# The first expert's opening tile, closed at the ninth token tile and worked out inside the end of attention

**Trace summary.** How to read it: one execution, slowest core, us unless ns; L and a number is a source line. 1 busy time by engine, 2 the same in 40 slices (tenths; PEclk the granted TensorE clock), 3 DMA queues, 4 the chain that set the end, 5 groups by cost and what they waited for, 6 DMA issues and landing times.

```text
span 645.8 us, 17139 instructions
## 1 busy us (share of the span) xinstructions
PE 625.2 (97%) x6460; PEld 545.5 (84%) x6460; DVE 395.9 (61%) x1070; ACT 321.2 (50%) x674; POOL 90.8 (14%) x160
## 2 busy tenths in 40 slices
PE   7799997899999999999999999999999999999997
PEld 6688885777788788988888898888888988888886
DVE  3688888211111224877777689777776888777753
ACT  4799994211112224645555557555555574444433
POOL 5323554511111111000000004000000040000000
PEclk8999999899999999999999999999999999999999
DMA  9877869899997866213222116222222242222002
GB/s 155 177 172 175 196 177 356 274 328 351 306 321 252 308 212 190 83 40 91 88 77 72 61 49 213 73 79 83 80 67 63 65 163 67 68 73 74 16 0 98
DMA packets 114899, 93.56 MB, mean 145 GB/s; under 512 B 63660, under 2 KB 90800, under 8 KB 114832
## 3 DMA queue, kind: packets, MB, share of 16 engines
q1 hardware_dynamic: 105152, 79.00, 42.3%
q0 software_dynamic: 3648, 11.00, 4.5%
q10 hardware_dynamic: 6032, 2.68, 1.8%
HBM read 80.08 MB, written 12.97 MB: 144 GB/s over the span
## 4 chain that ended last, share of the span: by engine, by line
PE 87%; DMA 9%; issue 1%; SPq 1%; ACT 1%; ACTq 1%; DVE 0%; DVEq 0%
PE bank L1098 31%; PE av L1040 28%; PE bank L999 7%; PE av L1011 7%; DMA xin<-x_rows 4%; PE bank L810 3%; PE bank L870 2%; PE av L854 2%; PE bank L795 2%; DMA w1s<-in_moe_w 2%; DMA w2s<-in_moe_w 2%; PE av L978 1%; PE bank L900 1%; PE av L1027 1%; DMA qraw<-in_q 1%
## 5 line engine op out<-in xcount | busy, mean ns | idle before, releaser
L1098 PE MATMUL bank<-o_hi,g_lo 128*128 128x512 f32 x288 | 114.0, 396 | 0.0
L1098 PE MATMUL bank<-o_hi,g_hi 128*128 128x512 f32 x288 | 113.9, 395 | 0.0
L1098 PE MATMUL bank<-o_lo,g_hi 128*128 128x512 f32 x288 | 113.5, 394 | 0.0
L1040 PE MATMUL av<-xc_hi,w_hi 128*128 128x384 f32 x344 | 89.5, 341 | 0.0
L1040 PE MATMUL av<-xc_hi,w_lo 128*128 128x384 f32 x344 | 88.3, 337 | 0.0
L1040 PE MATMUL av<-xc_lo,w_hi 128*128 128x384 f32 x344 | 88.2, 337 | 0.0
L1779 DVE TENSOR_TENSOR g_lo<-act,g_hi 128x384 fp32r<-128x384 f32 x96 | 53.4, 556 | 43.6 <-ACT g_hi L1343 40.4
L1343 ACT CAST g_hi<-act 128x384 fp32r<-128x384 f32 x96 | 49.4, 515 | 51.5 <-DVE act L1772 49.4
L1040 PEld LDWEIGHTS av<-xc_hi,w_hi 128*128 128x128 f32 x344 | 63.0, 188 | 13.2 <-DVE act L1772 0.9
L999 PEld LDWEIGHTS bank<-xeT,w1s 128*64 128x64 f32 x2176 | 68.1, 140 | 6.0 <-issue 3.7
L1333 ACT ACTIVATE rel<-hq,half 128x384 f32<-128x384 f32 x60 | 37.0, 617 | 70.4 <-DVE hq L1765 70.4
(11 more groups left out here) (182 smaller groups left out, 907.8 us busy)
## 6 DMA issues: line engine op xcount, KB each, us to landing
w1s<-in_moe_w SPq DMA_DIRECT2D x32, 512.0 KB
w2s<-in_moe_w SPq DMA_DIRECT2D x32, 512.0 KB
wor<-in_moe_w_out SPq DMA_DIRECT2D x24, 512.0 KB, 3.6
wir<-in_moe_w_in SPq DMA_DIRECT2D x24, 256.0 KB, 4.2
wir<-in_moe_w_in SPq DMA_DIRECT2D x48, 128.0 KB, 4.1
qraw<-in_q SPq DMA_DIRECT2D x36, 128.0 KB
vnow<-in_v SPq DMA_DIRECT2D x36, 128.0 KB, 3.6
kraw<-in_k SPq DMA_DIRECT2D x34, 128.0 KB
```

The lines of the kernel that those rows point to most:

```text
L1040: last = pe.matmul(into[:, 0:GN], a[it % 2][:, W_AT[w], c, :], b[:, X_AT[x], c, :], start=(n == 0 and fresh), stop=(n == 3 * XQ * len(pair ...
L1098: last = pe.matmul(bank[tile][:, :], a[c][:, i * P:(i + 1) * P], b[it % 2][:, units(it)[c], :], start=(p == 0 and c in (0, 2) and n == 0), ...
```

**Starting point.**

| | before |
|---|---|
| median of 3 runs (lowest, highest) | 650.91 us (647.05, 652.53) |
| the profiled execution, its span | 647.51 us, 645.8 us |
| TensorE busy | 625.2 us (97%) |
| VectorE busy | 395.9 us (61%) |
| ScalarE busy | 321.2 us (50%) |
| GpSimd busy | 90.8 us (14%) |
| first expert product (L999) | 2176 matmuls, 68.6 us |
| second expert product (L1011) | 544 matmuls, 62.5 us |
| moved by DMA | 93.56 MB, 145 GB/s over the span |

**Computes.**

```python
rel = pos[:, None] - pos[None, :]
scores = np.where((rel >= 0) & (rel < 64), scale * q @ k.T, -1e9)
x = softmax(scores) @ v                       # 2304 tokens x 512

do_compute = x @ w_skip > 0
xc = x[do_compute]
logits = xc @ w_gate                          # 8 experts
e_idx = np.argmax(logits, axis=1)
gate_w = softmax(logits)[arange, e_idx]
for e in range(8):
    mask = e_idx == e
    h = np.maximum(xc[mask] @ w1[e], 0.0)     # 512 -> 1024
    y[mask] = gate_w[mask, None] * (h @ w2[e])  # 1024 -> 512
out[do_compute] = xc + y

h = out @ w_in                                # 512 -> 2048
return (h * np.clip(h + 3.0, 0.0, 6.0) / 6.0) @ w_out
```

**Patch.** Every expert region grows by a tile. When the ninth token tile has been ranked, VectorE rounds the first expert's count up to 64 rows if it is below (`close_opening`; the rows left open hold zeroes written at the start), and ranks of later tokens go on from there. SyncE waits for the first nine scatters alone, loads the opening rows before `w2`, and TensorE and ScalarE work the opening tile out between the last logits and ranks; most empty matmuls there are taken out. The first expert has at least 3 tiles. ScalarE loads the second tile's rows ahead of the loop.

```diff
-    R = N + 2 * ET
+    R = N + 3 * ET
...
             load_w1(sp, 0)
-            load_w2(sp, 0)
...
             sp.sem_inc(s_ready, RD0)
-            later = not_full(sp, 0)
             sp.wait_ge(s_scatw, 16 * NTW)
-            sp.wait_ge(s_ready, later)
-            fixed(sp)
             load_rows(sp, slice(R0, R0 + ET))
+            load_w2(sp, 0)
...
-            then(pool.memset(least[:, 0:1], 2.0))
+            then(pool.memset(least[:, 0:1], 3.0))
...
+                if T == 3:
+                    pool.wait_ge(s_const, 1)
+                    pool.dma_start(x_rows[R0:R0 + ET, :], zrow[:, :, :].rearrange("p h c -> p (h c)")).then_inc(s_open, 16)
+                if T == 10:
+                    pool.wait_ge(s_open, 16)
...
             transpose_xs(NT - 1)
-            idle_turns(4)
-            logits(NT - 1)
-            idle_turns(2)
-            transpose_lg(NT - 1)
-            idle_turns(12)
-            ranks(NG - 1)
...
+            pe.wait_ge(s_xin, 32)
+            transpose_x()
+            logits(NT - 1)
+            wait_w1(pe, 0)
+            pe.wait_ge(s_xetc, 1)
+            first_product(0, 0, first_bank(0))
+            transpose_lg(NT - 1)
+            first_product(0, 1, first_bank(0)).then_inc(s_h, 1)
+            for m in range(1, FC // 2):
+                first_product(0, 2 * m, first_bank(m))
+                first_product(0, 2 * m + 1, first_bank(m)).then_inc(s_h, 1)
+            ranks(NG - 1)
+            wait_w2(pe, 0)
+            for f in range(FC):
+                if f % 2 == 0:
+                    pe.wait_ge(s_hc, f // 2 + HC0 + 1)
+                last = second_of_expert(0, f)
+            last.then_inc(s_y, 1)
             pe.wait_ge(s_rkc, NG)
-            pe.wait_ge(s_xin, 32)
+            pe.wait_ge(s_xin, 2 * 32)
             transpose_x()
...
             take_xs(NT - 1)
-            take_logits(NT - 1)
-            weigh(NG - 1)
...
+            sc.wait_ge(s_xet, 1 + XT0)
+            take_xe()
+            take_logits(NT - 1)
+            relu_of_tile(HB0, 0, first_bank(0))
+            weigh(NG - 1)
+            for m in range(1, FC // 2):
+                relu_of_tile(HB0, m, first_bank(m))
...
-            later = not_full(sc, 1)
-            sc.wait_ge(s_xet, 1 + XT0)
-            take_xe()
+            later = not_full(sc)
             sc.wait_ge(s_scats, 16 * (NTS - NTW))
+            sc.wait_ge(s_ready, later + 1)
+            fixed(sc)
+            sc.wait_ge(s_xmid, 1 + XM0)
+            load_rows(sc, slice(R0 + ET, R0 + 2 * ET))
             sc.wait_ge(s_tbl, 1)
             bounds = first_bounds(sc)
+            sc.wait_ge(s_xet, 2 + XT0)
+            take_xe()
...
+            def close_opening(G):
+
+                dve.wait_ge(s_rkc, G)
+                then(dve.scalar_tensor_tensor(out=gap[:, :], in0=cb[:, G, 0:1], scalar=float(R0 + ET), in1=cb[:, G, 0:1],
+                                              op0=ALU.max, op1=ALU.subtract))
+                then(dve.tensor_scalar(cb[:, G, 0:1], cb[:, G, 0:1], float(R0 + ET), 0.0, ALU.max, ALU.add))
...
             take_logits(NT - 2)
+            dve.wait_ge(s_xin, 32)
+            dve.tensor_copy(xmid[:, :], xin[:, :]).then_inc(s_xmid, 1)
```

More of the change, by code:

```diff
@@ L46, in attention_moe_mlp_kernel @@
     ET = W
-    R = N + 2 * ET
+    R = N + 3 * ET
     R0 = N + ET
     NC = NE + 1
-    TMAX = N // ET + NE
+    TMAX = N // ET + NE + 1
     NEG = 1.0e9
@@ L196, in attention_moe_mlp_kernel @@
         full = sb("full", [P, 1])
-        whole = sb("whole", [P, 2], i32)
+        whole = sb("whole", [P, 1], i32)
+        gap = sb("gap", [P, 1])
+        pgap = sb("pgap", [P, GT])
         bank = [ctx.enter_context(nc.psum_tensor(f"bank{i}", [P, 512], fp32)) for i in range(6)]
@@ L253, in attention_moe_mlp_kernel @@
         s_pad0 = sem("s_pad0")
+        s_open = sem("s_open")
         s_padp = sem("s_padp")
@@ L353, in lg_bank, with first_bank @@
             return bank[7] if T < NT - 4 else bank[2 + T % 2]
+        def first_bank(m):
+            return (bank[1], bank[4], bank[0], bank[5])[m]
         def xs_bank(T):
@@ L529, in load_rows, with not_full @@
                 eng.dma_start(xin[h * ET:(h + 1) * ET, :], x_rows[row, h * HW:(h + 1) * HW]).then_inc(s_xin, 16)
-        def not_full(eng, n):
-            eng.wait_ge(s_whole, n + 1)
-            return eng.value_load(whole[0:1, n:n + 1], min_val=RD0 + 1 - TMAX, max_val=RD0 + 1)
+        def not_full(eng):
+            eng.wait_ge(s_whole, 1)
+            return eng.value_load(whole[0:1, 0:1], min_val=RD0 + 1 - TMAX, max_val=RD0 + 1)
         @block.sync
@@ L979, in transpose_x, with first_product, second_of_expert @@
                 last.then_inc(s_xet, 1)
+            def first_product(e, f, into):
+                for c in range(DC):
+                    for x in range(2):
+                        cols = f * P + x * W
+                        last = pe.matmul(into[x * W:(x + 1) * W, (f % 2) * ET:(f % 2 + 1) * ET],
+                                         w1s[e % 3][:, c, cols:cols + W],
+                                         xeT[:, c % 2, c // 2, :], start=(c == 0), stop=(c == DC - 1))
+                return last
+            def second_of_expert(e, f):
+                for x in range(2):
+                    last = pe.matmul(bank[6][x * ET:(x + 1) * ET, 0:DH], hT[:, f, :],
+                                     w2s[e % 3][:, f, x * DH:(x + 1) * DH],
+                                     start=(f == 0), stop=(f == FC - 1))
+                return last
+            pe.wait_ge(s_xin, 32)
[16 more added lines that the diff above has]
+            last.then_inc(s_y, 1)
             pe.wait_ge(s_rkc, NG)
-            pe.wait_ge(s_xin, 32)
+            pe.wait_ge(s_xin, 2 * 32)
             transpose_x()
@@ L986, in _ @@
             for e, first, end in expert_tiles(pe, bounds):
-                wait_w1(pe, e)
-                fixed(pe)
+                if e:
+                    wait_w1(pe, e)
+                    fixed(pe)
+                else:
+                    first = 1
                 with pe.Fori(0, end - first) as t:
@@ L994, in _ @@
                         pe.wait_ge(s_hc, g * (FC // 2) + m - 4 + HC0 + 1)
[L995 to L1002, removed]
+                        first_product(e, 2 * m, bank[m % 4])
+                        first_product(e, 2 * m + 1, bank[m % 4]).then_inc(s_h, 1)
                     pe.wait_ge(s_xin, g * 32 + 64)
                     transpose_x()
-                    wait_w2(pe, e)
+                    if e:
+                        wait_w2(pe, e)
                     pe.wait_ge(s_yc, g + YC0)
@@ L1009, in _ @@
                             pe.wait_ge(s_hc, g * (FC // 2) + f // 2 + HC0 + 1)
[L1010 to L1013, removed]
+                        last = second_of_expert(e, f)
                     last.then_inc(s_y, 1)
@@ L1209, in _, with relu_of_tile @@
             take_xs(NT - 1)
-            take_logits(NT - 1)
-            weigh(NG - 1)
             def take_xe():
                 sc.copy(xeT[:, :, :, :].rearrange("p c h s -> p (c h s)"), bank[7][:, 0:DH]).then_inc(s_xetc, 1)
+            def relu_of_tile(h, m, into):
+                sc.wait_ge(s_h, h + m + 1)
+                sc.activation(hT[:, 2 * m:2 * m + 2, :], into[:, 0:2 * ET].rearrange("p (f s) -> p f s", f=2),
+                              ACT.Relu).then_inc(s_hc, 1)
+            sc.wait_ge(s_xet, 1 + XT0)
[5 more added lines that the diff above has]
+                relu_of_tile(HB0, m, first_bank(m))
             def w_high(it):
@@ L1239, in o_high @@
                         wor[it % 2][:, :, :].rearrange("p u n -> p (u n)")).then_inc(s_ohi, 1)
-            later = not_full(sc, 1)
-            sc.wait_ge(s_xet, 1 + XT0)
-            take_xe()
+            later = not_full(sc)
             sc.wait_ge(s_scats, 16 * (NTS - NTW))
+            sc.wait_ge(s_ready, later + 1)
+            fixed(sc)
+            sc.wait_ge(s_xmid, 1 + XM0)
+            load_rows(sc, slice(R0 + ET, R0 + 2 * ET))
             sc.wait_ge(s_tbl, 1)
             bounds = first_bounds(sc)
+            sc.wait_ge(s_xet, 2 + XT0)
+            take_xe()
             def tile_ahead_of(g):
                 for m in range(FC // 2):
-                    sc.wait_ge(s_h, g * (FC // 2) - FC // 2 + HB0 + m + 1)
-                    sc.activation(hT[:, 2 * m:2 * m + 2, :], bank[m % 4][:, 0:2 * ET].rearrange("p (f s) -> p f s", f=2),
-                                  ACT.Relu).then_inc(s_hc, 1)
+                    relu_of_tile(g * (FC // 2) - FC // 2 + HB0, m, bank[m % 4])
                 sc.wait_ge(s_xet, g + 1 + XT0)
@@ L1259, in _ @@
                 if e == 0:
-                    with sc.Fori(0, end - 1) as t:
-                        sc.wait_ge(s_ready, t + later + 1)
+                    with sc.Fori(0, end - 2) as t:
+                        sc.wait_ge(s_ready, t + later + 2)
                         fixed(sc)
-                        sc.wait_ge(s_xmid, t + 1 + XM0)
```

(38 more changed lines are left out.)

**Effect.** The edit cost 0.86% of the run time.

The changed kernel takes 656.38 us (median of 26 runs, 650.05 to 661.62) against 649.72 us before (26 runs, 647.05 to 655.36). The ratio, which compares fast runs with fast runs, is 1.0086, 95% interval 1.0066 to 1.0106: slower, by a little under 1%. The prediction was 647.6 us, with a range up to 652.0.

A forecast was written before the change was run, and what follows sets the result against it. It took the kernel to be bound by latencies where the change acts, and behind them by TensorE. Second tile sooner -3.8 us, lasting store loss +0.5, sum -3.3 us: predicted 647.6 us, range 643.0 to 652.0.

The forecast's parts named there:

- the forecast saving: Whole kernel: second tile's start 3.8 us sooner, less 0.5 us of lasting loss, so -3.3 us.
- The kernel is bound by latencies here.: Where the change acts, around the opening tile: bound by latencies, and behind them by TensorE.
- The second tile's first product starts 3.8 us sooner.: TensorE after the opening tile: second tile's first product near 120.4 us instead of 124.21, lasting to the end.
- Routing slips by 2 to 4 us.: Last token tile's routing, behind the wait for the opening rows: 2 to 4 us later, delaying pads and first store.
- The stores catch up by about 1 us a tile, 0.5 us of lasting loss.: First expert tiles' stores: the delay shrinks by about 1 us a tile, leaving 0.5 us lost.
- The period of 6.5 to 7 us: Spacing of the expert tiles' stores, which pace the next tiles, against about 7.7 us of TensorE a tile.
- the clock's cost to the opening tile: Kernel before: the pause ahead of the opening tile's first product cost clock, 5.42 us where the next takes 3.73.
- The tile count stayed 17: Expert stage: tile count unchanged at 17, the first expert having five tiles and 64 rows by the ninth token tile.
- the rows landed near 108 us: Opening tile's load, behind the ninth scatter issued at 96.68: some 6.5 us to land, on chip near 108.
- The sentence on the other side: Strongest counter-case: routing slip reaches pads, store chain and following weight loads, isn't caught up; about 655 us, no own chance.
- the 6%: Whole kernel: chance 0.06 given to slower by over 1%.
- "within 1%": Whole kernel: chance 0.77 given to a time within 1% of the kernel before.

**Why the prediction was wrong.**

The main cause of the slower time: TensorE works the opening tile out in front of the last ranks of routing. So the last token tiles' ranks come late (11.4 us after the last token transposes instead of 4.4), and the last scatters, the zero rows and the stores of the first expert tiles follow. With the ranks alone put ahead of six of the eight first products the kernel took 651.0 us instead of 656.4 (before: 649.6 to 649.7). The same move, with the second tile's transposes ahead of the opening tile's second products in both kernels, brought 657.8 to 652.9 us. By the ratios that is 4.4 us each time, of 5.6 us lost. Why the remaining 1.2 us were lost and the forecast saving didn't come is read from the traces below, and no run isolates it. The wait for the rows in front of the last logits makes the ranks later too, but with the logits also moved ahead of it the kernel took 652.2 us, no less.

- **The kernel is bound by latencies here.** Right, but I followed the wrong one. I followed the rows of the opening tile, the chain that ended last. A second chain ran beside it with little to spare: ranks, positions, scatters, zero rows, first store. In the trace before, VectorE waited 1.45 us for the zero rows for its first result. The opening tile's rows could be had sooner, but the first result couldn't be written much sooner.
- **The second tile's first product starts 3.8 us sooner.** It started at 122.64 us against 124.21 (124.04 by the timeline). Attention had ended 1.16 us sooner in that execution, so only 0.2 to 0.4 us was gained. Its rows were asked for at 117.06 instead of 114.80, as that load stands in ScalarE's order behind the ReLUs of an opening tile that ran slowly; and after the transposes at 120.06 TensorE stood another 2.17 us.
- **Routing slips by 2 to 4 us.** It slipped by 7.1 us. Of this, 2.9 us are first products between one-hot and ranks, and 4.2 us come ahead of the one-hot: 3.16 us of waiting for the rows, and logits, transpose and one first product (16 matmuls) in its way at the lower clock.
- **The stores catch up by about 1 us a tile, 0.5 us of lasting loss.** This is the step that failed. The first store came 9.2 us later (137.64 against 128.41), or 10.4 us counted from the last token transposes, more than routing's slip of 7.1. The third tile's second products were 10.4 us late by the same count and the MLP 7.7 us, so the kernel won back 2.7 us in fourteen tiles and not 1 us in each. The period of 6.5 to 7 us was misread as well: the two stores shown are 7.62 us apart, hardly less than TensorE's 7.7 us a tile, and only the next two periods are 6.86 and 6.40 us. The late zero rows fell behind the next expert's weights: their issue began at 122.94 us, when w1's load had begun at 119.94, where before it had been 116.85 ahead of 119.44. (SyncE starts that load when the second tile's rows have landed, so late ranks don't hold it back.) They took 6.5 us to land instead of 4.6 (medians); the write of zero rows that VectorE waited for took 8.63 us, where in the kernel before the one issued last, at 117.98 us, had landed by 121.33, after 3.4 us. VectorE waited 11.1 us for them. In all three kernels with late ranks the zero rows were issued behind that w1 load and VectorE waited 9.5 to 11.5 us; in all five others they were issued ahead of it and it waited 2.5 us at most. That the weights' traffic slowed them is what the order in the traces suggests; it wasn't tried by itself. The Trainium skill ("DMA: Bandwidth & Descriptors", section "Queues, rings and completion order") says that each DMA engine takes turns between the queues that have work, packet by packet. The slower landings would fit it, and no run here isolates it.
- **What I left out: idle time costs clock.** I named the clock's cost to the opening tile of the kernel before (5.42 us against 3.73), and put down nothing for the idle time that the change itself would make. It brought more of it. TensorE was busy 1.19 of the 4 us before 108 us, and the granted clock was 0.50 in the next four, which is the lower level, 1.2 GHz, and 0.71 in the four after. It did so again after the 4.64 us of waiting for the third tile's rows: the second tile's second products, next in order, took 5.94 us instead of 3.67. The Trainium skill ("TensorE: Matmul & The Clock Gate", "Part 1: The HAM clock gate") has the clock at either 1.2 or 2.4 GHz by recent activity; the trace agrees: cut into windows of 1 us, these two stretches have 0.50 or 1.00 in all but the windows in which the clock changes. Filling the first pause with empty matmuls held the clock at 1.00 there, though not in front of the second products (6.47 us), and the kernel still took 655.3 us; with the ranks ahead it took 651.0 us in spite of two slow stretches. So the clock goes along with the loss and isn't its main cause; what share it has stays open.
- **Why the early start bought nothing even with the ranks ahead.** The time then came to 651.0 us, not to the forecast 647.6. In that trace TensorE finished the opening tile's first products at 114.0 us, stood 4.43 us and took 6.45 us for the second products. Those products need all of w2, whose load now begins behind the rows (105.07 us against 98.61 in the kernel before) and whose last piece was issued by 111.26 us. The profile files this wait under "issue", so w2 is an inference: in three traces the products began 6.3 to 7.2 us after the issues of w2 had ended (118.44 after 111.26, 121.68 after 115.24, 120.45 after 114.12), 2.5 to 4.1 us after the last ReLU, the only other thing that they wait for, and in the changed kernel, where the ranks came first, they began 5.9 us after (116.37 after 110.50) and hardly waited. Where the second tile's transposes went ahead of these products, TensorE waited 5.14 us for the second tile's rows instead, and the kernel took 652.9 us. Each variant found another load to wait for. The experiments don't divide what is left further: no run put w2 back ahead of the rows with the opening tile early. The interval of the 651.0 us kernel (0.9993 to 1.0044) also allows no difference at all from the kernel before.
- **What was right.** The tile count stayed 17 (2176 and 544 matmuls), the rows landed near 108 us (108.30), and the load order alone costs nothing (650.5 us, ratio 1.0002, 0.9969 to 1.0034). The sentence on the other side had the mechanism and nearly the time: routing's slip reaches the zero rows and stores and isn't caught up, "about 655 us". I gave it no chance of its own, and ended the range at 652.0; the 6% were for slower by over 1%, which even 655 us is not. The measured 0.86% falls into "within 1%", which had 77%, but with the wrong sign. The profile offered what was needed to weigh it. In the kernel before, VectorE's second result, which must be written before TensorE may start the third tile's second products, waited 6.21 us for the first store and ended at 135.11 us, and those products started at 135.94:

```profile
134.63 0.48 DVE L1715 SCALAR_TENSOR_TENSOR yo<-av,xres 128x256 f32<-128x256 f32 x1
135.94 3.67 PE L1011 MATMUL av<-w2s,hT 128*64 128x256 f32 x32
```

So the store chain had 0.8 us of slack there, and the prediction charged 0.5 us for a slip of 2 to 4 us.

**What to carry to other kernels.**

Work moved into an engine's idle gap delays all that stands behind it in that engine's order, and a wait moved there delays it most; price the chain that owned the gap, not only the one that gains. Before counting a late start as caught up, look how close the second chain runs at the handover: here the result that the next products needed ended 0.8 us before they started. Judge an edit by the medians of many runs as well as by a trace: the profiled execution of the best variant didn't show its gain. An opening tile worked out early is worth only what the next tile can start early, and that is set by its own loads.

**What the runs showed of the hardware that was not expected.**

- Empty matmuls in a pause of TensorE held the granted clock at 1.00 through the stretch behind it; without them it was 0.50 and 0.71 in two windows of 4 us. 112 small products took 3.49 us with them and 4.97 us without.
- Small transfers to HBM behind a stream of weights took 6.5 to 7.0 us to land (medians), against 3.0 to 5.7 us where they were issued ahead of it. That the stream is the reason wasn't tried by itself.
- In the profiled executions the end of attention (start of the last token transposes) lay between 104.5 and 109.6 us, though no edit touches what stands before it apart from loads and a few small instructions. Starts of two executions are to be compared from such a common point.
